# Writing the rounded and low rows of q and k in place, and the bits' copies from ScalarE's queue

**Profile.** How to read it: one execution, slowest core, us unless ns; L and a number is a source line. 1 busy time by engine, 2 the same in 40 slices (tenths; PEclk the granted TensorE clock), 3 DMA queues, 4 the chain that set the end, 5 groups by cost and what they waited for, 6 DMA issues and landing times.

```text
span 661.2 us, 8510 instructions
## 1 busy us (share of the span) xinstructions
PE 612.1 (93%) x3196; PEld 481.6 (73%) x3196; DVE 363.6 (55%) x580; ACT 263.9 (40%) x384; POOL 242.8 (37%) x181
## 2 busy tenths in 40 slices
PE   8589969797969799999999999999999999999996
PEld 7455647474747465688888888888888888999995
DVE  5586647464756572146542266645874435666551
ACT  2145535353636556455444333334333321433330
POOL 5077667676766778406102020000000247121111
PEclk9699998989988999999999999999999987999999
DMA  4566464646464440553004300005555339999000
GB/s 107 137 170 161 121 163 119 163 118 163 119 164 119 107 103 20 144 168 111 1 0 144 127 1 0 1 17 196 194 193 188 120 143 349 401 339 337 19 12 25
DMA packets 48011, 87.36 MB, mean 132 GB/s; under 512 B 10238, under 2 KB 20478, under 8 KB 47970
## 3 DMA queue, kind: packets, MB, share of 16 engines
q1 hardware_dynamic: 46370, 82.38, 40.8%
q0 software_dynamic: 1280, 3.65, 1.5%
q10 hardware_dynamic: 320, 0.79, 0.4%
HBM read 59.27 MB, written 8.44 MB: 102 GB/s over the span
## 4 chain that ended last, share of the span: by engine, by line
PE 82%; DMA 8%; DVE 5%; issue 2%; SPq 1%; ACT 0%; POOL 0%; POOLq 0%; DVEq 0%; ACTq 0%
PE banks L1347 20%; PE banks L1355 20%; PE banks L1492 9%; DMA k_hi_rows_T<-bits 7%; PE banks L1513 7%; PE banks L1304 6%; PE banks L1291 5%; PE banks L1267 5%; PE banks L1292 4%; PE banks L1322 2%; DVE qk_lo_T L894 2%; DVE row_max L921 1%; DVE bits L914 1%; PE banks L1315 1%; PE banks L1254 1%
## 5 line engine op out<-in xcount | busy, mean ns | idle before, releaser
L921 DVE TENSOR_REDUCE row_max<-banks 128x1 f32<-128x768 f32 x96 | 91.0, 955 | 67.2 <-PE banks L1267 65.8
L1347 PE MATMUL banks<-x_hi,w_split 128*128 128x512 f32 x384 | 126.4, 390 | 0.9 <-ACT probs L725 0.9
L583 POOL TENSOR_TENSOR probs_sum<-probs_sum,probs 128x768 f32<-128x768 f32 x64 | 115.2, 1801 | 20.1 <-ACT probs L725 14.5
L725 ACT ACTIVATE probs<-banks 128x768 f32<-128x768 f32 x96 | 77.7, 812 | 105.5 <-PE banks L1292 105.1
L1355 PE MATMUL banks<-w_split,g_hi 128*128 128x512 f32 x384 | 118.6, 390 | 0.0
L1092 DVE SCALAR_TENSOR_TENSOR g<-g,banks 128x512 f32<-128x512 f32 x48 | 33.0, 687 | 133.4 <-ACT g L824 133.4
L821 ACT ACTIVATE g<-banks 128x512 f32<-128x512 f32 x48 | 28.7, 598 | 157.0 <-PE banks L1347 156.9
L1347 PEld LDWEIGHTS banks<-x_hi,w_split 128*128 128x128 f32 x384 | 72.1, 188 | 17.3 <-ACT probs L725 1.2
L1267 PE MATMUL banks<-k_hi_rows_T,q_hi_rows_T 96*128 96x384 f32 x192 | 54.0, 377 | 32.0 <-DMA k_hi_rows_T<-bits 25.0
L1355 PEld LDWEIGHTS banks<-w_split,g_hi 128*128 128x128 f32 x384 | 71.7, 188 | 14.8
L1291 PE MATMUL banks<-q_lo_hi_T,k_hi_lo_T 128*128 128x384 f32 x192 | 75.4, 393 | 1.6 <-DVE row_max L921 0.8
(11 more groups left out here) (161 smaller groups left out, 865.3 us busy)
## 6 DMA issues: line engine op xcount, KB each, us to landing
expert_w<-in_moe_w SPq DMA_DIRECT2D x32, 1024.0 KB, 6.7
qk_T<-in_qk_t SPq DMA_DIRECT2D x14, 384.0 KB, 9.0
w_raw<-in_moe_w_in SPq DMA_DIRECT2D x16, 256.0 KB, 3.8
w_raw<-in_moe_w_out SPq DMA_DIRECT2D x16, 256.0 KB, 5.5
v_nat<-in_v SPq DMA_DIRECT2D x16, 192.0 KB, 3.0
q_lo_hi_T<-qk_hi_T SPq DMA_DIRECT2D x16, 192.0 KB, 3.3
q_lo_hi_T<-qk_lo_T SPq DMA_DIRECT2D x16, 192.0 KB, 3.8
rden_rows<-den_rows SPq DMA_DIRECT2D x8, 384.0 KB
```

The source lines that it names most:

```text
L583: pool.tensor_tensor(total, before_it, part, ALU.add).then_inc(s_["sum_step"], 1)
L725: act.activation(probs[:, n % RING, :, 0:HALF], psum("SCORES", n // QT, n % QT), ACT.Exp, scale=float(D) ** -0.5).then_inc(s_["exp_done"], 1)
L921: dve.tensor_reduce(mx[:, t:t + 1], psum("MAX", h, t), AX.XY, ALU.max).then_inc(s_["max_done"], 1)
L1347: mm = pe.matmul(banks[:, g % 2, 0:BN], w, x, start=(c == 0 and i == 0), stop=(c == KC - 1 and i == 2))
```

**Old kernel.**

| what | before |
|---|---|
| median of three runs | 664.45 us |
| profiled execution | 663.35 us |
| its span | 661.2 us |
| TensorE busy | 612.1 us (93%) |
| VectorE busy | 363.6 us (55%) |
| ScalarE busy | 263.9 us (40%) |
| GpSimd busy | 242.8 us (37%) |
| granted TensorE clock, mean | 0.96 of full speed |

**Reference program.**

```python
q_bits = (np.einsum('bhsd,dk->bhsk', q, proj) > 0).astype(np.int64)
k_bits = (np.einsum('bhsd,dk->bhsk', k, proj) > 0).astype(np.int64)
q_bucket = np.sum(q_bits * powers, axis=-1)
k_bucket = np.sum(k_bits * powers, axis=-1)
mask = q_bucket[:, :, :, None] == k_bucket[:, :, None, :]
scores = scale * np.matmul(q, k.transpose(0, 1, 3, 2))
scores = np.where(mask, scores, -1000000000.0)
scores = scores - np.max(scores, axis=-1, keepdims=True)
attn = np.exp(scores)
attn = attn / (np.sum(attn, axis=-1, keepdims=True) + 1e-09)
return np.matmul(attn, v).astype(np.float32)
```

**Patch.** ScalarE writes the high part of both q and k straight into `qb` (its first 64 rows are the rows that it needs; the k rows in the rest are overwritten later by the bits or meet zero rows of `kb`); for head 0 it writes them into the third set. VectorE (GpSimd for heads 0 and 1) writes the low part straight into `qa`. ScalarE then rounds the k rows once more into `kb`, and the q rows once more into the second half of `qa`, after the low k rows there have been copied out. Two row copies a head remain, both to `ka`. The two bit copies are issued by ScalarE, after its fifth exponential of a head. The tiles `qk_hi_T` and `qk_lo_T` are gone. The diff's main parts:

```diff
@@ -113,8 +113,6 @@
         free_at = place["at"]
 
         qk_T = [sb(f"qk_T{u}", [P, S], F32)[0] for u in range(2)]
-        hi = sb("qk_hi_T", [P, S], F32R)[0]
-        lo = sb("qk_lo_T", [P, S], F32R)[0]
         stage = sb("bits", [P, S], F32)[0]
         attn_end = place["at"]
 
...
@@ -272,10 +271,18 @@
             if eng is nc.gpsimd:
                 eng.sem_inc(s_["pool_passed"], 1)
 
-        def copied(h):
-
-
-            return rows_copied[h % 3], 96 * (h // 3 + 1) - (32 if h % 3 == 0 else 0)
+        def copied(sems, h):
+
+
+            return sems[h % 3], 16 * (h // 3 + 1)
+
+        def low_made(h):
+
+            return (s_["first_low"], h + 1) if h < 2 else (s_["lo_done"], h - 1)
+
+        def high_of(h):
+
+            return qb[2 if h == 0 else h % 3]
 
         def bits_there(h):
 
...
@@ -340,8 +347,9 @@
         def _(sp):
             def load_qk(h):
                 if h >= 2:
-                    sp.wait_ge(s_["lo_done"], h - 1)
                     sp.wait_ge(s_["pj_done"], h - 1)
+                    sp.wait_ge(*low_made(h - 2))
+                    sp.wait_ge(s_["q_rows_done"], h - 1)
                 rows = slice(0, P if h >= 2 else D)
                 sp.dma_start(qk_T[h % 2][rows, :], qk_t[h][rows, :]).then_inc(qk_loaded[h % 2], 16)
 
...
@@ -356,32 +364,17 @@
                 sp.dma_start(w_raw[j][:, 1, :].rearrange("p (c f) -> p c f", f=P), w_in_v[j]).then_inc(w_loaded[j % W_AHEAD], 16)
                 sp.dma_start(w_raw[j][:, 3, :], w_out_v[j]).then_inc(w_loaded[j % W_AHEAD], 16)
 
-            def copy_rows(h):
+            def copy_k_hi(h):
                 i = h % 3
                 if h >= 3:
                     sp.wait_ge(s_["st_done"], QT * (h - 2))
                 sp.wait_ge(s_["hi_done"], h + 1)
-                for n, (dst, src) in enumerate(((qb[i][0:D, :], hi[0:D, :]), (kb[i][0:D, :], hi[D:P, :]),
-                                                (qa[i][D:P, :], hi[0:D, :]), (ka[i][0:D, :], hi[D:P, :]))):
-                    if h == 0 and n != 2:
-                        continue
-                    sp.dma_start(dst.bitcast(F32), src.bitcast(F32)).then_inc(rows_copied[i], 16)
-
-            def copy_low_rows(h):
+                sp.dma_start(ka[i][0:D, :].bitcast(F32), high_of(h)[D:P, :].bitcast(F32)).then_inc(k_hi_copied[i], 16)
+
+            def copy_k_lo(h):
                 i = h % 3
-                sp.wait_ge(s_["lo_done"], h + 1)
-                for dst, src in ((qa[i][0:D, :], lo[0:D, :]), (ka[i][D:P, :], lo[D:P, :]))[:1 if h == 0 else 2]:
-                    sp.dma_start(dst.bitcast(F32), src.bitcast(F32)).then_inc(rows_copied[i], 16)
-
-            def copy_bits(h):
-                i = h % 3
-                sp.wait_ge(s_["bits_done"], h + 1)
-                sp.wait_ge(s_["others_ready"], 2)
-                if h >= 3:
-                    sp.wait_ge(s_["st_done"], QT * (h - 2))
-                for dst, row in ((qb[i], 0), (kb[i], K_BITS)):
-                    sp.dma_start(dst[BIT_ROW:BIT_ROW + 2 * BITS, :].bitcast(F32), stage[row:row + 2 * BITS, :])\
-                        .then_inc(bits_copied[i], 16)
+                sp.wait_ge(*low_made(h))
+                sp.dma_start(ka[i][D:P, :].bitcast(F32), qa[i][D:P, :].bitcast(F32)).then_inc(k_lo_copied[i], 16)
 
             def load_den(pair):
                 sp.wait_ge(s_["den_ready"], 2 * pair + 2)
...
@@ -409,12 +402,11 @@
                 sp.dma_start(pj[:, :], proj.unsqueeze(0).broadcast_to([2, D, BITS])).then_inc(s_["const_loaded"], 16)
             load_qk(1)
             load_v(0)
-            copy_rows(0)
-            copy_low_rows(0)
-            copy_rows(1)
-            copy_bits(1)
+            copy_k_hi(0)
+            copy_k_lo(0)
+            copy_k_hi(1)
             load_v(1)
-            copy_low_rows(1)
+            copy_k_lo(1)
             load_qk(2)
             with nc.allow_non_contiguous_dma(reason="small"):
                 sp.dma_start(w_ge[:, :, 0:EXPERTS], w_gate.rearrange("(c p) e -> p c e", p=P))\
...
@@ -428,12 +420,11 @@
                 if h % 2 and h >= 3:
                     load_den(h // 2 - 1)
                 if h + 2 < HEADS:
-                    copy_rows(h + 2)
-                    copy_low_rows(h + 2)
+                    copy_k_hi(h + 2)
+                    copy_k_lo(h + 2)
                 if h % 2 and h >= 3:
                     store_rden(h // 2 - 1)
                 if h + 2 < HEADS:
-                    copy_bits(h + 2)
                     load_v(h + 2)
                 if h % 2 and h >= 3:
                     load_rden(h // 2 - 1)
...
@@ -553,19 +544,20 @@
 
 
             for i in (1, 2):
-                for x in (qb[i], kb[i]):
-                    done = pool.memset(x[D:P, :].bitcast(F32), 0.0)
-                done.then_inc(s_["const_step"], 1)
+                pool.memset(kb[i][D:P, :].bitcast(F32), 0.0).then_inc(s_["const_step"], 1)
                 pool.wait_ge(s_["const_step"], 2 + i)
                 pool.memset(kb[i][NEG_ROW:NEG_ROW + QT, :].bitcast(F32), 1.0).then_inc(s_["others_ready"], 1)
                 pool.wait_ge(s_["others_ready"], i)
 
             pool.wait_ge(s_["rows_ready"], 1)
             pool.wait_ge(s_["hi_done"], 1)
-            pool.tensor_scalar(qb[0][0:D, :], hi[0:D, :].bitcast(F32), 1.0, 1.0, ALU.mult, ALU.mult)\
+            pool.tensor_scalar(qb[0][0:D, :], high_of(0)[0:D, :].bitcast(F32), 1.0, 1.0, ALU.mult, ALU.mult)\
                 .then_inc(s_["first_rows"], 1)
-            pool.tensor_tensor(lo[:, :], qk_T[0][:, :], hi[:, :].bitcast(F32), ALU.subtract).then_inc(s_["lo_done"], 1)
-            pool.wait_ge(s_["lo_done"], 1)
+            for h in range(2):
+                pool.wait_ge(s_["hi_done"], h + 1)
+                pool.tensor_tensor(qa[h][:, :], qk_T[h][:, :], high_of(h)[:, :].bitcast(F32), ALU.subtract)\
+                    .then_inc(s_["first_low"], 1)
+                pool.wait_ge(s_["first_low"], h + 1)
 
             def add_probs(h, i):
 
...
@@ -710,11 +702,33 @@
             def round_qk(h):
 
                 act.wait_ge(qk_loaded[h % 2], 32 if h < 2 else 16 * (h // 2 + 2))
-                if h:
-                    act.wait_ge(*copied(h - 1))
-                if h == 1:
-                    act.wait_ge(s_["first_rows"], 2)
-                act.activation(hi[:, :], qk_T[h % 2][:, :], ACT.Copy).then_inc(s_["hi_done"], 1)
+                if h == 2:
+                    act.wait_ge(s_["first_rows"], 1)
+                    act.wait_ge(s_["first_low"], 1)
+                    act.wait_ge(*copied(k_hi_copied, 0))
+                act.activation(high_of(h)[:, :], qk_T[h % 2][:, :], ACT.Copy).then_inc(s_["hi_done"], 1)
+
+            def k_rows(h):
+
+                if h < 3:
+                    act.wait_ge(s_["others_ready"], 2)
+                    act.wait_ge(s_["rows_ready"], 1)
+                act.activation(kb[h % 3][0:D, :], qk_T[h % 2][D:P, :], ACT.Copy).then_inc(s_["k_rows_done"], 1)
+
+            def q_rows(h):
+
+                act.wait_ge(*copied(k_lo_copied, h))
+                act.activation(qa[h % 3][D:P, :], qk_T[h % 2][0:D, :], ACT.Copy).then_inc(s_["q_rows_done"], 1)
+
+            def copy_bits(h):
+
+                i = h % 3
+                act.wait_ge(s_["bits_done"], h + 1)
+                act.wait_ge(*low_made(h))
+                act.wait_ge(*copied(k_hi_copied, h))
+                for dst, row in ((qb[i], 0), (kb[i], K_BITS)):
+                    act.dma_start(dst[BIT_ROW:BIT_ROW + 2 * BITS, :].bitcast(F32), stage[row:row + 2 * BITS, :])\
+                        .then_inc(bits_copied[i], 16)
 
             def exponential(n):
 
...
@@ -766,13 +780,11 @@
             act.activation(table[:, :], thr[:, :], ACT.Copy).then_inc(s_["table_in"], 1)
 
             round_qk(0)
-            act.wait_ge(s_["rows_ready"], 1)
-            act.wait_ge(s_["hi_done"], 1)
-            act.activation(kb[0][0:D, :], hi[D:P, :].bitcast(F32), ACT.Copy).then_inc(s_["first_rows"], 1)
-            act.dma_start(ka[0][0:D, :].bitcast(F32), hi[D:P, :].bitcast(F32)).then_inc(rows_copied[0], 16)
-            act.wait_ge(s_["lo_done"], 1)
-            act.dma_start(ka[0][D:P, :].bitcast(F32), lo[D:P, :].bitcast(F32)).then_inc(rows_copied[0], 16)
+            k_rows(0)
             round_qk(1)
+            k_rows(1)
+            copy_bits(1)
+            q_rows(0)
 
             for h in range(HEADS):
                 n = QT * h
...
@@ -780,6 +792,7 @@
                 exponential(n + 1)
                 if h + 2 < HEADS:
                     round_qk(h + 2)
+                    k_rows(h + 2)
                 exponential(n + 2)
                 if h % 2 and 5 <= h < 5 + 2 * EARLY:
                     high_of_w(h // 2 - 2)
...
@@ -790,9 +803,15 @@
                 exponential(n + 3)
                 if h:
                     outputs(h - 1)
+                else:
+                    q_rows(1)
                 exponential(n + 4)
+                if h + 2 < HEADS:
```

(20 more changed lines are left out.)

**Outcome.** Change in run time: -3.5%.

The kernel after took 643.93 us, the median of four runs (636.14 to 647.36), against 664.47 us before; the ratio is 0.9653, 95% interval 0.9555 to 0.9752. That is faster, by 20.5 us by the medians. One run of the four, that of 647.36 us, counts as slow, and the ratio is that of the other three, whose mean is 641.3 us, to the 664.4 us of before. These three lie 9.5 us apart, the runs of before 4 us. The profiled execution is the shortest, 636.14 us, so its span shows 27.5 us of gain.

A forecast was written before the change was run, and what follows sets the result against it. TensorE was taken to bound the attention stage, standing still every second head for the bit copies. 27 us there plus 4 us at the start gave 664.5 - 31 = 633 us, 80% range 617 to 652.

The forecast's parts named there:

- What bound the kernel: Attention stage: TensorE bounds, but every second head waits for the two bit copies, six waits, 25.0 us in all.
- six times 7.3 us: Attention stage: up to 4.8 + 2.5 = 7.3 us to win for two heads, six times, 44 us, not all coming back.
- The clock: After each wait, 384-column matmuls advance every 0.32 us instead of 0.17 for some 5 us, costing another 2.5 us.
- When ScalarE issues the bits: Bit copies issued only after the fifth exponential, 2 us later than now; 1 to 2 us of wait may stay per head.
- ScalarE and GpSimd: ScalarE's idle time holds two more 0.84 us row passes a head; GpSimd, waiting 5.40 us for reciprocal rows, nears the limit.
- the forecast's way to be slower: In-order ScalarE holds exponentials back for copies: 3 us more in 14 heads, about 705 us; slower by over 1%: 0.05.
- 4.5 us gained in two heads: Attention stage: 4.5 of the possible 7.3 us counted as gained for two heads, 27 us in all.
- The start: Start: without ScalarE's 7.64 us idle wait for a low-row copy before rounding head 1, 4 us gained.

The follow-up runs named there:

- the best run: Kernel after, with SyncE issuing the reciprocal rows' load only once ScalarE has issued both bit copies of head h + 2: 632.62 us, ratio 0.9531.

**Why the prediction came close, and where its steps missed.**

The change made the kernel faster because four of six row copies, 768 KB a head, no longer go over the DMA engines, where in every second head they had stood behind 768 KB of loads. With two row copies and the bits' copies left in SyncE's queue the kernel took 634.3 us; with the same bytes put back as copies into tiles that nobody reads it took 672.2 us, and before the change 664.5. Moving the bits' copies to ScalarE's queue alone gave 665.7 us. The forecast was 633 us with a range of 617 to 652; 643.9 were measured, so the direction was right and the gain a third smaller (20.5 us by the medians, 23 by the means behind the ratio, instead of 31). That the sum came this close is in part luck: several of its terms missed, and not all the same way.

*What bound the kernel.* Said: TensorE, which stands still in every second head for the two bit copies, six times for 25 us, and then runs at the lower clock. The waits were there and are gone, but only five were long, 4.2 to 5.5 us; the sixth was 0.67 us, so six times 7.3 us was one time too many. That the bits were the ones waited for was only half of it: the last row copy, issued at 120.34, took 10.0 us and landed at about 130.3, half a microsecond earlier. The profile puts a wait for several semaphores down to the one that came last. When the bits were taken out of the way alone, the five waits stayed, 25.5 us where they had been 24.4, behind that row copy. The forecast named both the bytes and the queue as causes and didn't ask which; all of the gain was the bytes. It did not ask why every second head waits either: there the reciprocal rows' load and the load of q and k, 384 KB each, went out 5 us ahead of the first row copy (111.95 and 112.61 against 117.19). Whether the two loads alone, moved away with all six copies kept, would have ended the waits was not tried. The Trainium skill, "DMA: Bandwidth & Descriptors", section "Issuing engines are not separate DMA queues", says that DMAs from different engines run on the same 16 DMA engines and that issuing from several of them saves only the time of issue. This case's runs agree: 665.7 us against 663.4.

*The clock.* Said: 2.5 us on top of each wait, as the matmuls then run slower. The mechanism held, the size was somewhat high: two heads before took 32.4 us, 6.7 more than two undisturbed heads of 12.86, of which 4.8 were the wait and 1.9 the rest. The granted clock of the attention stretch was 0.93 before, 0.98 after, and 1.00 in the run without long waits in that stretch. In the stretch 159.2 to 163.0 us, right behind a wait of 2.33 us, it was 0.57, near the lower of the two levels (1.2 of 2.4 GHz); the wait and what followed cost 3.6 us, as head 10 to 11 took 16.48 us and not 12.86.

*When ScalarE issues the bits.* Said: only after its fifth exponential has ended, 2 us later than now, so that 1 to 2 us of wait stay in each head. This step failed. In the profile after the two bit copies were issued at 152.84 and 153.60, while the exponential that stands ahead of both in the program began at 153.61. VectorE had ended the bits at 152.32. The issue lagged them by 0.5 us, and most heads had no wait left. It came 0.12 us behind the end of the last score matmul that this exponential reads (152.39 and 0.33 us): ScalarE's issue was held until the exponential could run, not until it had run. The two issues took 1.5 us and not 1.2.

*What stayed instead.* Not foreseen: three waits of 2.3 to 2.5 us in the profiled execution. They come where SyncE's 384 KB load of the reciprocal rows goes out just ahead of the second bit copy (153.25 against 153.60, 182.38 against 182.94, 212.22 against 212.78) and not where it goes out behind it (101.74 and 128.33 against 101.50 and 127.62). It isn't a law: at 75.22 against 75.74 no wait followed. With SyncE made to issue that load only after ScalarE's bit copies the kernel took 632.6 us instead of 643.9 by the medians, some 9 us less by the means, with runs 1.8 us apart instead of 9.5. So most of what the gain fell short by went into this. In the profiled execution the three heads cost 9.8 us over undisturbed ones. That the longer, unprofiled runs have more such heads is an inference from the spread; no trace shows it. That 632.6 is the 633 of the forecast is a coincidence, as its 4 us at the start were not there in that run either. Making the load wait until the bits had landed went too far: 646.2 us, because it and the load behind it then delayed the next head's k copy to 7.7 us, and the bits wait for that copy.

*ScalarE and GpSimd.* Said: ScalarE has room for two more passes of 0.84 us a head, and GpSimd comes nearer to its limit. ScalarE's busy time rose from 263.9 to 290.8 us and did not bind. That it would stand still for the copies it awaits, the forecast's way to be slower, came in small: four times behind the bit copies between 60 and 240 us, 2.9 us in all. Where the reciprocal rows' load was held until the bits had landed it was six times and 16.8 us. GpSimd did not bind either, with 12.86 us a head in the undisturbed heads and 186.2 of 190 us of TensorE work in the best run. I had counted 4.5 us gained in two heads, six times, 27 us. It is 6.7 where no wait remains (32.4 less two times 12.86), and 3.1 where one does. From head 3 to head 15 the five long heads of before cost 33.9 us over undisturbed ones, and the profiled execution of after gained 24.2 us in all. So one wait too many and too small a gain for each all but cancelled.

*The start.* Said: 4 us. This term failed too; it measured nothing. The first maxima of head 1 came 5.8 us earlier (20.55 instead of 26.31), but the maxima of head 2 ended at the same time as before (50.64 and 50.61). SyncE's load of head 3 now waits for the q rows of head 1, until 30.89; the high k copy of head 2 stands behind it, the bits behind that, and TensorE waited 3.19 us with the slower clock after it. With that load moved behind the copies the wait was 0.41 us and the maxima of head 2 ended at 46.25, 4.4 us earlier, so it was this load that took the 4 us of the start. The kernel took 638.0 us then, not separable from 643.9 by its interval.

**What to carry to other kernels.**

When a matmul waits for a small copy at the end of a queue, look at what landed just before it: if the DMA share is near 1 in the stretch ahead and the copies before it take 10 us instead of 3, the bytes are the likely cause. Another queue gave nothing here, and engines with idle time that wrote the operand in place gave the whole gain. Ask also what went out just ahead of the copies: here the same copies took 3 to 4 us without two large loads ahead of them. When small urgent copies and a large unhurried load are issued by two different engines, their order is not fixed; one semaphore that puts the load behind the copies' issue, not behind their landing, was worth some 9 us here and brought the spread of the runs from 9.5 to 1.8 us. After such a change follow what a buffer's new reader holds back in the issuing engine's order: here one load waited for a pass of ScalarE and took a whole head's copies with it.

**What the runs showed of the hardware that was not expected.**

- ScalarE issued DMAs ahead of activations that stand before them in its program: the first bit copy went out at 152.84, the second output pass and the fifth exponential, both ahead of it in the program, began at 153.01 and 153.61. What these activations wait for had come by then: in nine of the twelve heads from head 4 on the first bit copy went out 0.11 to 0.13 us behind the end of the last score matmul that the exponential ahead of it reads, and in the other three (88.61, 114.80 and 140.72) 0.11 to 0.14 us behind the landing of the high k copy, the copy's own condition. An issue that overtakes an activation which still has to wait was not seen; the ends of matmuls are modelled.
- A 384 KB load issued 0.35 us ahead of a 36 KB copy in another queue let the copy's reader start 5.64 us after the copy's issue (153.60 to 159.24); with the load 0.81 us behind the copy, the reader started 3.14 us after it (156.43 to 159.57) and didn't wait. With no such load near, readers that did wait started 2.35 to 2.38 us after the issue (35.88 to 38.23, 115.56 to 117.94). The Trainium skill, "DMA: Bandwidth & Descriptors", section "Queues, rings and completion order", has each DMA engine take turns between the queues a packet at a time, and not a descriptor at a time. The delay that the runs show is of the kind which that leaves room for; how the packets of the two lay on the engines was not separated here.
